# Third head's raw rows in a place of their own, an accumulator copy moved ahead of two others, and one vector addition moved ahead of a routing round

## The diff under test

The raw query and key rows of head 2 get a place of their own in the part of the weight area that is free in this stage, and their two loads are issued directly behind the four loads of the first pair. Head 3 alone is loaded after the first pair's parts are made. GpSimd reads head 2 from the new place and waits for `first_lows` before its pairs. In ScalarE's last four moves of the mish layer the copy of the experts' first product comes between the second and the third move; before it came after the fourth. In units 2 and 3 VectorE's `make_u2` comes before the routing round.

```diff
--- before.py
+++ after.py
@@ -75,6 +75,8 @@
 
     t_q = nc.alloc_sbuf_tensor_at("t_q", [P, 2, S], F32R, offset=shared.w_lo_at)
     t_k = nc.alloc_sbuf_tensor_at("t_k", [P, S], F32R, offset=shared.w_lo_at + 8 * S)
+
+    third_raw = nc.alloc_sbuf_tensor_at("third_raw", [P, 2, S], F32, offset=shared.w_lo_at + 12 * S + 8 * P)
     pq_both = nc.alloc_sbuf_tensor_at("pq_both", [P, P], F32R, offset=shared.w_lo_at + 12 * S)
     pk_both = nc.alloc_sbuf_tensor_at("pk_both", [P, P], F32R, offset=shared.w_lo_at + 12 * S + 4 * P)
     w_raw = nc.alloc_sbuf_tensor_at("w_raw", [P, 4, 2 * NC], F32, offset=shared.w_lo_at)
@@ -178,11 +180,12 @@
         sp.dma_start(q_raw[0:D, 1, :], q_t[1, 0:D, :]).then_inc(first_loaded[1], 16)
         sp.dma_start(k_raw[:, 0, :], k_t[0, :, :]).then_inc(first_loaded[2], 16)
         sp.dma_start(k_raw[:, 1, :], k_t[1, :, :]).then_inc(first_loaded[3], 16)
+        sp.dma_start(third_raw[:, 0, :], q_t[2, :, :]).then_inc(heads_loaded[0], 16)
+        sp.dma_start(third_raw[:, 1, :], k_t[2, :, :]).then_inc(heads_loaded[0], 16)
 
         sp.wait_ge(first_lows, 4)
         sp.wait_ge(head_parts, 8)
-        for h in range(2, 4):
-            load_qk(h, [heads_loaded[h % 2]] * 2)
+        load_qk(3, [heads_loaded[1]] * 2)
         for h in range(4):
             load_v(h)
 
@@ -239,13 +242,14 @@
 
                 pool.wait_ge(items_used, pair_scored(h // 2 - 2))
             q_low, k_low = q_st[D:P, slot, :], k_mask[0:D, slot, :]
-            round_high(pool, q_st[:, slot, :], q_raw[:, raw, :], one[:, :]).then_inc(head_parts, 1)
+            q_rows, k_rows = (third_raw[:, 0, :], third_raw[:, 1, :]) if h == 2 else (q_raw[:, raw, :], k_raw[:, raw, :])
+            round_high(pool, q_st[:, slot, :], q_rows, one[:, :]).then_inc(head_parts, 1)
             pool.wait_ge(head_parts, 4 * h + 1)
-            pool.tensor_tensor(q_low, q_raw[D:P, raw, :], as_f32(q_low), ALU.subtract).then_inc(head_parts, 1)
+            pool.tensor_tensor(q_low, q_rows[D:P, :], as_f32(q_low), ALU.subtract).then_inc(head_parts, 1)
             pool.wait_ge(head_parts, 4 * h + 2)
-            round_high(pool, k_hi[:, slot, :], k_raw[:, raw, :], one[:, :]).then_inc(head_parts, 1)
+            round_high(pool, k_hi[:, slot, :], k_rows, one[:, :]).then_inc(head_parts, 1)
             pool.wait_ge(head_parts, 4 * h + 3)
-            pool.tensor_tensor(k_low, k_raw[0:D, raw, :], as_f32(k_hi[0:D, slot, :]), ALU.subtract)\
+            pool.tensor_tensor(k_low, k_rows[0:D, :], as_f32(k_hi[0:D, slot, :]), ALU.subtract)\
                 .then_inc(head_parts, 1)
             pool.wait_ge(head_parts, 4 * h + 4)
 
@@ -264,6 +268,8 @@
                     pool.wait_ge(both_made, 2 * i + j)
                 round_high(pool, dst[rows, :], as_f32(src[rows, j, :]), one[rows, :]).then_inc(both_made, 1)
         pool.wait_ge(both_made, 4)
+
+        pool.wait_ge(first_lows, 4)
         for pair in range(1, PAIRS):
             if pair >= 3:
                 x_low(pair - 3)
@@ -735,6 +741,8 @@
         def move_y(c):
             act.wait_ge(tiles_done, c * M1 + M1)
             for i in range(CT):
+                if c == NX - 1 and i == 2:
+                    meanwhile(M1)
                 act.activation(y_raw[:, i, c * NC:(c + 1) * NC], acc[i][:, :], ACT.Copy).then_inc(y_moved, 1)
 
         mish_high(act, 1, hid[1])
@@ -1136,6 +1144,12 @@
             part(u, 5, 0)
             part(u, 5, 1)
 
+    def move_t1(act, q):
+        act.wait_ge(p1_done, q + 1)
+        if q >= 1:
+            act.wait_ge(u3_made, q)
+        act.activation(t1[:, :], bank_a, ACT.Copy).then_inc(t1_made, 1)
+
     def w1_high(act, r):
         act.wait_ge(a_loaded[r % 2], 16 * (r // 2 + 1))
         if r >= 2:
@@ -1162,6 +1176,8 @@
             x_high(act, 0, k - 3)
         if k in (14, 15):
             w1_high(act, k - 14)
+        if k == 16:
+            move_t1(act, 0)
 
     def scalar(act):
         def w2_high(v):
@@ -1172,12 +1188,6 @@
             else:
                 act.wait_ge(tiles_done, 3 * M1)
             act.activation(w2_hi[:, v % 4, :], stage_b[:, v % 2, :], ACT.Copy).then_inc(w2_hi_made, 1)
-
-        def move_t1(q):
-            act.wait_ge(p1_done, q + 1)
-            if q >= 1:
-                act.wait_ge(u3_made, q)
-            act.activation(t1[:, :], bank_a, ACT.Copy).then_inc(t1_made, 1)
 
         def c11_high(q):
             act.wait_ge(p2_done, q + 1)
@@ -1206,7 +1216,8 @@
         for u in range(UNITS):
             w, b = u // 2, u % 2
             q, r = 2 * u, 2 * u + 1
-            move_t1(q)
+            if u >= 1:
+                move_t1(act, q)
             if b == 0:
                 w2_high(4 * w)
             c11_high(q)
@@ -1216,7 +1227,7 @@
             c_high(q, 1)
             if u == 0:
                 move_logits()
-            move_t1(r)
+            move_t1(act, r)
             c_high(q, 2)
             if u == 0:
                 move_turned()
@@ -1372,9 +1383,9 @@
 
         for u in range(UNITS):
             q, r = 2 * u, 2 * u + 1
+            make_u2(q)
             if u in EARLY_ROUND:
                 normalise_columns(EARLY_ROUND[u])
-            make_u2(q)
             c11_low(q)
             if u == 0:
                 make_t(dve, 1, 0)
```

## The computation

```python
q_bits = (q @ proj > 0); k_bits = (k @ proj > 0)            # 6 bits each
mask = bucket(q_bits)[:, :, :, None] == bucket(k_bits)[:, :, None, :]
scores = where(mask, scale * q @ k.T, -1e9)
x = softmax(scores) @ v                                     # 16 heads, S = 768, D = 64
h = x @ w_in; x = (h * tanh(softplus(h))) @ w_out           # 1536 x 512, hidden 2048
P = exp(x @ w_gate - max)
for _ in range(8):
    P /= P.sum(1, keepdims=True) + 1e-9
    P /= P.sum(0, keepdims=True) + 1e-9
    P *= N / E
out = sum(P[:, e:e+1] * (relu(x @ w1[e]) @ w2[e]) for e in range(8))
```

## Where the time went without the edit

| what | before |
|---|---|
| median time of 3 runs | 1516.96 us (1513.46 to 1517.3) |
| the profiled execution's own time | 1514.72 us |
| its span | 1512.9 us |
| TensorE matmul busy | 1500.0 us, 99% |
| TensorE weight load busy | 1294.7 us, 86% |
| VectorE busy | 705.3 us, 47% |
| GpSimd busy | 561.1 us, 37% |
| ScalarE busy | 556.4 us, 37% |
| mean granted TensorE clock | 0.999 of full speed |
| chain that ended last, share of TensorE | 97% |

### Profiler output for the unedited kernel

One profiled execution on the slowest core, in us unless ns is written; L12 is line 12 of the kernel. 1 busy time (PEld: TensorE's weight loads), 2 busy tenths in 40 slices (PEclk: granted clock), 3 DMA queues, 4 the chain that ended last, 5 costly groups with the idle time before them and its releaser, 6 DMA issues.

```text
span 1512.9 us, 19793 instructions
## 1 busy us (share of the span) xinstructions
PE 1500.0 (99%) x7714; PEld 1294.7 (86%) x7714; DVE 705.3 (47%) x1248; ACT 556.4 (37%) x1034; POOL 561.1 (37%) x420
## 2 busy tenths in 40 slices
PE   7999999999999999999999999999999999999999
PEld 6777777888888888999889998899889998899888
DVE  7777774111122367645444544445444444444444
ACT  6777776444453432234222232232322312223221
POOL 5553554444443434325043151331522315324040
PEclk9999999999999999999999999999999999999999
DMA  5343333333331201011010110101101101011011
GB/s 170 105 137 115 105 93 105 104 97 98 98 97 42 72 0 57 0 57 56 1 56 2 55 57 0 57 15 42 56 1 56 38 19 57 1 56 49 8 37 61
DMA packets 38173, 88.32 MB, mean 58 GB/s; under 512 B 4736, under 2 KB 6912, under 8 KB 38080
## 3 DMA queue, kind: packets, MB, share of 16 engines
q1 hardware_dynamic: 37792, 86.92, 18.6%
q10 hardware_dynamic: 288, 0.13, 0.0%
HBM read 74.26 MB, written 3.15 MB: 51 GB/s over the span
## 4 chain that ended last, share of the span: by engine, by line
PE 97%; DMA 1%; DVE 1%; POOL 0%; ACT 0%; SPq 0%; issue 0%; POOLq 0%
PE ps L1061 12%; PE ps L1062 12%; PE ps L1060 11%; PE wide_ps L992 10%; PE wide_ps L994 10%; PE wide_ps L993 10%; PE ps L363 5%; PE ps L348 4%; PE ps L703 3%; PE wide_ps L650 3%; PE wide_ps L649 3%; PE ps L702 3%; PE wide_ps L648 3%; PE ps L701 3%; PE wide_ps L304 2%; PE wide_ps L305 2%
## 5 line engine op out<-in xcount | busy, mean ns | idle before, releaser
L1062 PE MATMUL ps<-w_lo,ge_hi 128*128 128x512 f32 x768 | 300.2, 391 | 0.0
L1061 PE MATMUL ps<-w_hi,ge_lo 128*128 128x512 f32 x768 | 299.9, 391 | 0.0
L1060 PE MATMUL ps<-w_hi,ge_hi 128*128 128x512 f32 x768 | 299.4, 390 | 0.0
L939 POOL TENSOR_TENSOR w_lo<-stage_a,w_hi 128x512 fp32r<-128x512 f32 x64 | 63.6, 1014 | 513.9 <-ACT w_hi L1149 513.9
L1332 DVE SCALAR_TENSOR_TENSOR out_sb<-ps,route,out_sb 128x512 f32<-128x512 f32 x168 | 126.2, 751 | 228.4 <-PE ps L1062 228.4
L1189 ACT ACTIVATE ge_hi<-c 128x384 fp32r<-128x384 f32 x192 | 96.9, 525 | 296.5 <-DVE c L1294 167.0
L1062 PEld LDWEIGHTS ps<-w_lo,ge_hi 128*128 128x128 f32 x768 | 144.1, 188 | 30.3
L1061 PEld LDWEIGHTS ps<-w_hi,ge_lo 128*128 128x128 f32 x768 | 144.1, 188 | 28.7
L1060 PEld LDWEIGHTS ps<-w_hi,ge_hi 128*128 128x128 f32 x768 | 144.2, 188 | 28.4
L992 PE MATMUL wide_ps<-xa_hi,w_hi 128*128 128x384 f32 x448 | 150.6, 336 | 1.0 <-DVE u L1277 0.6
L994 PE MATMUL wide_ps<-xa_hi,w_lo 128*128 128x384 f32 x448 | 150.1, 335 | 0.0
(11 more groups left out here) (172 smaller groups left out, 2966.8 us busy)
## 6 DMA issues: line engine op xcount, KB each, us to landing
staged<-slices SPq DMA_DIRECT2D x44, 512.0 KB, 3.7
stage_a<-slices SPq DMA_DIRECT2D x32, 512.0 KB, 5.2
stage_b<-slices SPq DMA_DIRECT2D x64, 256.0 KB, 3.0
k_raw<-k_t SPq DMA_DIRECT2D x16, 384.0 KB, 4.7
q_raw<-q_t SPq DMA_DIRECT2D x14, 384.0 KB, 3.5
v_sb<-v_p SPq DMA_DIRECT2D x16, 192.0 KB, 2.5
out<-out_sb SPq DMA_DIRECT2D x12, 256.0 KB, 2.0
q_mask<-q_st SPq DMA_DIRECT2D x14, 192.0 KB, 3.7
```

Of the source, the lines that this page charges most:

```text
L1060: pe.matmul(bank, ge_hi[:, f, rows], w2_hi[:, f, :], start=(f == 0), stop=False)
L1061: pe.matmul(bank, ge_lo[:, f, rows], w2_hi[:, f, :], start=False, stop=False)
L1062: last = pe.matmul(bank, ge_hi[:, f, rows], w2_lo[:, f, :], start=False, stop=(f == 3))
```

## Measured

New time over old: 0.9951, so close to no change.

| what | before | after |
|---|---|---|
| median | 1516.28 us (1513.46 to 1517.3, 5 runs) | 1508.77 us (1508.53 to 1509.15, 5 runs) |
| profiled execution's own time | 1514.72 us | 1509.15 us |
| its span | 1512.9 us | 1507.2 us |
| TensorE matmul busy | 1500.0 us | 1498.6 us |

The ratio is 0.9951, with a 95% interval from 0.9938 to 0.9965: faster by 0.5%, clear of 1. The medians lie 7.5 us apart, but the two profiled spans only 5.7 us; a later comparison of the same two kernels gave a ratio of 0.9962 (0.9948 to 0.9976), which is 5.8 us.

The account below looks back on a forecast made before the run. The prediction took TensorE, busy 99% of the span, to bound the kernel. It summed 3.3 + 1.5 + 1.0 - 0.2 = 5.6 us, from 1516.96 to 1511.4 us, between 1508.0 and 1515.0.

Parts of the forecast that it names:

- GpSimd's run of splits, with the copy `t_q` of the split query rows behind it, sets when the second pair's bits start: Before the second pair's bits: GpSimd idles 3.45 us for head 2's rows, and TensorE begins the bits 3.47 us late.
- Run and copy end just ahead of TensorE, so 3.3 of the 3.47 us go: Splits end near 25.1 us, `t_q` lands about 25.4 us, both just before TensorE arrives: 3.3 us saved.
- The half clock behind the idle time goes with it: After TensorE's wait the clock averages 0.86 over 12 us; without the idle time it should stay up, saving 1.5 us.
- The two small moves: In the experts, waits of 0.43 us in unit 0 and 0.57 us in unit 2 go: 1.0 us saved.
- 0.2 us for the added loads' traffic: At the start, 768 KB more in flight while the first pair's keys land: 0.2 us lost.
- The strongest way to a slower time: Added loads share DMA engines with the first pair's key rows, delaying the start some 3 us: about 1519 us.
- The size as a whole: Over the whole kernel, 5.6 us less, from 1516.96 to 1511.4 us; faster by over 0.3% was given 0.66.

Follow-up runs that it names:

- the full change again: The whole change measured once more on another chip, beside 9 fresh runs of the kernel before: 1508.42 us, ratio 0.9962 (0.9948 to 0.9976).

## Looking back

### Why the prediction was right, and what it had wrong

The main cause of the gain: TensorE, which bounds the kernel, no longer idles 3.47 us for the second pair's heads and no longer runs behind that at half clock. With the early rows alone the kernel took 1510.14 us beside 1514.45 us of the kernel before, a ratio of 0.9967. In the traces of the kernels before and after, this is 4.6 of the 5.7 us; the other 1.1 us are the two small moves. Point by point:

- **GpSimd's run of splits, with the copy `t_q` of the split query rows behind it, sets when the second pair's bits start.** Right, but the two are not one, and the last link is the copy. In the kernel before, GpSimd ended at 28.55 us, the copy landed at 28.85 us and the bits began at 29.10 us. With the full change GpSimd ended at 24.70 us, 3.85 us sooner, and the bits began at 26.04 us, 3.06 us sooner. With heads 2 and 3 loaded later still, GpSimd, the copy and the bits all moved by 3.0 us the other way, and the span by 3.4 us. With the two small moves alone GpSimd and the copy parted: GpSimd ended 0.75 us sooner than in the kernel before, yet the copy took 6.04 us from issue to landing instead of 4.73 us, and the bits began 0.27 us later. Why a copy of the same size takes 4.7 us in one execution and 6.0 us in another stays open.
- **Run and copy end just ahead of TensorE, so 3.3 of the 3.47 us go.** The wait went in the first execution; in another one of the same kernel TensorE still waited 0.23 us for the copy. The 3.06 us fit the forecast (3.3 us, less 0.2 us for the added traffic) in part by luck. In that execution TensorE itself was ready for the bits only at 26.04 us, 0.41 us later than in the kernel before, behind a start at half clock. The other execution of the full change had its bits at 25.31 us, 3.79 us sooner than the kernel before, and the one with the early rows alone at 25.80 us, 3.30 us sooner.
- **The half clock behind the idle time goes with it.** Right in the traces, 1.5 us forecast. From the second pair's first bits to the experts' first matmul the kernel before took 508.35 - 29.10 = 479.25 us and the one after 503.76 - 26.04 = 477.72 us, 1.53 us less. With most of the idle time filled by transposes that nobody reads, and nothing loaded sooner, it took 477.64 us. So this is the clock and not the earlier data. The other traces agree: 479.21 and 479.58 us behind idle times of 4.3 and 7.0 us, 477.67 and 477.74 us where at most 0.4 us were left. The Trainium skill ("TensorE: Matmul & The Clock Gate", "What's actually happening") has the throttled state as the default that activity releases; the granted clock of 0.51 after the idle time and of 1.00 with the filled wait agree with that.
- **The two small moves (the copy of the experts' first product, and the vector addition ahead of the routing round) bring 1.0 us.** Right in the traces: from the experts' first matmul to the end the three executions with these moves took 1003.4 to 1003.5 us, the four without them 1004.6 us, 1.1 us more. No wait of TensorE came up behind what was put off for them. By time alone this part is too small to be seen (0.9994, 0.9985 to 1.0003).
- **0.2 us for the added loads' traffic.** Not borne out. The executions with the added loads had their first scores at 12.76, 13.10 and 13.95 us, those without at 12.76, 12.79, 12.80 and 13.29 us: no steady delay. The latest of them, 13.95 us, goes with a clock that fell at the start: there TensorE's first bits ran at a mean granted clock of 0.60, and the other execution of the same kernel had its first scores at 12.76 us.
- **The strongest way to a slower time, a start delayed by the added loads**, did not come about, as the same numbers show.
- **The size as a whole.** The spans give 3.06 + 1.53 + 1.11 = 5.70 us, where 5.6 us were forecast; the first pair of medians gives 7.5 us, so the time came out at 1508.77 us, not 1511.4 us. The step that missed is the base of the sum: it took the median of three runs of before, 1516.96 us, as the place to subtract from. Over 27 runs that median is 1514.45 us, with a spread of 4.2 us. Subtracted from there, 5.6 us give 1508.9 us, beside 1508.77 and 1508.42 us measured.

The kernel before spreads more than the one after, and that is itself a sign. Its executions ran from 1512.69 to 1516.84 us (27 runs); with the idle time filled they ran from 1512.85 to 1513.97 us (11 runs), and the full change from 1508.22 to 1509.72 us (two sets of 5). With the small moves alone, where the idle time stays, they ran from 1511.57 to 1516.12 us (11 runs). With the heads loaded later still, and 7.00 us of idle time, they ran from 1516.95 to 1519.19 us (11 runs).

The mean granted clock of each execution goes with its time. Of 36 executions of the kernel before, beside the experiments, the 11 with a mean clock of 1.000 took 1512.69 to 1513.55 us, the 15 with 0.999 took 1513.52 to 1516.04 us, and the 10 with 0.996 to 0.998 took 1514.32 to 1516.84 us. With the idle time filled, all 11 had 0.999 or 1.000, and their median of 1513.26 us is that of the first group (1513.29 us). So the 1.5 us of one trace is probably one value of many: an estimate from these medians and ranges is next to nothing in the fastest executions of the kernel before and about 3.5 us in the slowest. That the low clock lies behind this one wait in the executions without a trace is argued, not shown. Of a kernel's start the Trainium skill ("TensorE: Matmul & The Clock Gate", "What's actually happening") says that the number of slow matmuls varies from run to run; the two traces of the full change agree, with mean granted clocks of 0.60 and 1.00 from 7.36 to 11.30 us.

### What to carry to other kernels

Where one engine bounds the kernel and hardly ever waits, look for the few long waits that it has, and follow the chain back from them: here a load that was held back only because its buffer was taken cost 3.5 us after the splits and the copy that hang on it, and a place of its own was free. Count the clock behind the idle time too, as a term of its own; filling the wait with work that nobody reads tells the two apart in one trace. Where a wait hangs on a chain, look up which link ends last: here it was a copy, and an engine that was done 0.75 us sooner did not make it land sooner. Before a gain of 0.4 per cent is subtracted from a median, see how far the executions of the kernel before lie apart: with three runs the base was off by 2.5 us, close to half the gain.

### What was not expected of the hardware

The granted clock fell at the start of one execution of the full change, and not in another with the same instructions. In the first, TensorE idled 1.88 us before its first bits, and the clock was 0.60 from 7.36 to 11.30 us; within that it was 1.00 up to 8.10 us and then 0.50, the level of 1.2 GHz. With the early rows alone TensorE idled 1.56 us there and the clock was 1.00 over the same stretch, in the full change again 1.4 us and 1.00, and in the kernel before, after 1.75 us, the windows from 7.83 to 13.30 us show 1.00. What made the difference stays open. In the first execution the first scores came 0.85 us later than with the early rows alone (13.95 against 13.10 us), but the second pair's bits only 0.24 us later (26.04 against 25.80 us), in part since the other kernel lost 0.36 us in a wait of its own there.

After 7.00 us of idle time the clock was low already inside the wait. Windows of the kernel with the heads loaded later still, over the wait and behind it, with the granted clock third from the end:

```profile
25.12:32.12 7.00, 0.01 (x1) 0.03 (x1) 0.96 (x4) 1.48 (x4) 6.19 (x4) 0.81 0.68 197
32.12:35.00 2.88, 2.88 (x9) 2.88 (x10) 0.51 (x1) 0.00 (x0) 0.00 (x0) 0.50 0.75 209
```

Yet the road from the bits to the experts took only 479.58 us, 0.3 us more than after an idle time of 3.47 us: the part of the low clock that fell into the idle time cost nothing here.
